# Attention scores in one fp32 matmul per head instead of three split passes

**Profiler page.** How to read it: one execution, slowest core, us unless ns; L and a number is a source line. 1 busy time by engine, 2 the same in 40 slices (tenths; PEclk the granted TensorE clock), 3 DMA queues, 4 the chain that set the end, 5 groups by cost and what they waited for, 6 DMA issues and landing times.

```text
span 778.4 us, 11191 instructions
## 1 busy us (share of the span) xinstructions
PE 744.2 (96%) x4120; PEld 678.1 (87%) x4120; DVE 340.0 (44%) x615; ACT 271.0 (35%) x571; POOL 120.5 (15%) x137
## 2 busy tenths in 40 slices
PE   4789999999989999999999999999999999999998
PEld 3677778877779999999999888998889988899886
DVE  7778888978872222222442312422224222152111
ACT  4657867777752221222332201322013220042000
POOL 3264565554620000010000000000000000000000
PEclk9889999999989999999999999999999999999999
DMA  4531232133040000001220120301103012010011
GB/s 133 132 81 40 64 95 70 43 94 82 34 136 1 1 1 1 1 1 52 77 89 1 56 55 1 107 0 54 54 0 108 0 35 73 0 54 0 27 41 54
DMA packets 44171, 37.87 MB, mean 49 GB/s; under 512 B 32752, under 2 KB 33776, under 8 KB 44144
## 3 DMA queue, kind: packets, MB, share of 16 engines
q1 hardware_dynamic: 44144, 37.52, 16.4%
HBM read 35.15 MB, written 2.36 MB: 48 GB/s over the span
## 4 chain that ended last, share of the span: by engine, by line
PE 85%; DVE 5%; ACT 5%; issue 3%; SPq 0%; DMA 0%; ACTq 0%; DVEq 0%
PE ps L1157 26%; PE ps L1168 25%; PE ps L1112 13%; PE ps L1125 6%; PE ps L943 3%; PE ps L992 3%; PE ps L955 3%; PE ps L970 2%; PE ps L937 2%; ACT ht_hi L475 2%; DVE ht_lo L667 2%; ACT ht_lo L475 1%; DVE negmax L747 1%; DVE wb_lo L667 1%; ACT acc L519 1%
## 5 line engine op out<-in xcount | busy, mean ns | idle before, releaser
L645 ACT ACTIVATE ht_hi<-ps 128x384 fp32r<-128x384 f32 x96 | 47.3, 492 | 233.4 <-PE ps L1157 233.4
L1157 PE MATMUL ps<-xt_hi,wa_hi 128*128 128x384 f32 x384 | 128.3, 334 | 0.0
L1157 PE MATMUL ps<-xt_hi,wa_lo 128*128 128x384 f32 x384 | 128.3, 334 | 0.0
L1157 PE MATMUL ps<-xt_lo,wa_hi 128*128 128x384 f32 x384 | 128.3, 334 | 0.0
L1168 PE MATMUL ps<-wb_hi,ht_hi 128*128 128x512 f32 x288 | 112.1, 389 | 0.0
L1168 PE MATMUL ps<-wb_lo,ht_hi 128*128 128x512 f32 x288 | 112.1, 389 | 0.0
L1168 PE MATMUL ps<-wb_hi,ht_lo 128*128 128x512 f32 x288 | 112.0, 389 | 0.0
L908 DVE SCALAR_TENSOR_TENSOR ht_lo<-ps,ht_hi 128x384 fp32r<-128x384 f32 x96 | 53.4, 556 | 121.9 <-ACT ht_hi L645 121.9
L919 DVE SCALAR_TENSOR_TENSOR acc<-ps,dpe,acc 128x512 f32<-128x512 f32 x36 | 27.0, 750 | 154.1 <-PE ps L1168 154.1
L667 DVE TENSOR_TENSOR ht_lo<-ps,ht_hi 128x512 fp32r<-128x512 f32 (+7 forms) x120 | 65.8, 560 | 16.4 <-ACT ht_hi L475 14.4
L442 POOL TENSOR_TENSOR acc<-acc,rowinv 128x128 f32<-128x128 f32 (+4 forms) x80 | 67.5, 872 | 35.2 <-DVE rowinv L740 28.9
(11 more groups left out here) (131 smaller groups left out, 1292.9 us busy)
## 6 DMA issues: line engine op xcount, KB each, us to landing
stage<-in_moe_w_dram SPq DMA_DIRECT2D x48, 512.0 KB, 3.6
out_dram<-acc SPq DMA_DIRECT2D x9, 256.0 KB, 2.0
q_sb<-in_q_dram SPq DMA_DIRECT2D x16, 128.0 KB, 2.3
k_sb<-in_k_dram SPq DMA_DIRECT2D x16, 128.0 KB, 2.3
v_sb<-in_v_dram SPq DMA_DIRECT2D x16, 128.0 KB, 2.3
stage<-in_moe_w_out_dram SPq DMA_DIRECT2D x3, 512.0 KB, 5.0
z_sb<-in_z_prev_dram SPq DMA_DIRECT2D x8, 64.0 KB, 4.0
acc<-in_moe_w_out_dram SPq DMA_DIRECT2D x1, 512.0 KB, 5.8
```

Of the source, the lines that this page charges most:

```text
L645: act.activation(ht[0][:, ff * T + t * NC:ff * T + (t + 1) * NC], ps[:, j % 4, 0:NC], ACT.Relu)\
L1157: m = pe.matmul(ps[:, j % 4, 0:NC], wa[x][:, c * F + ff * P:c * F + (ff + 1) * P], xt[y][:, c * T + t * NC:c * T + (t + 1) * NC], start=c ...
```

**Starting point.**

- time, median of 3 runs: 779.99 us (776.75 to 781.36)
- the profiled execution: 780.27 us, its span 778.4 us
- PE busy in the span: 744.2 us, 96%
- DVE busy / ACT busy / POOL busy: 340.0 / 271.0 / 120.5 us
- stretch 138 to 165 us (27 us, about 1.1 steps): PE busy 25.38, DVE 23.57, ACT 20.71, POOL 16.11 us, granted clock 1.00
- stretch 0 to 30 us: PE busy 15.65, DVE 21.65, ACT 15.21 us, granted clock 0.89
- stretch 240 to 778 us (dense products): PE busy 535.21 of 538.00 us

**Computes.**

```python
scores = scale * np.matmul(q, k.transpose(0, 1, 3, 2))        # B, H, S, D = 2, 8, 576, 64
scores = np.where(causal, -1000000000.0, scores)
scores = scores - scores.max(-1, keepdims=True)
a = np.exp(scores)
a /= a.sum(-1, keepdims=True) + 1e-09
local = np.matmul(a, v)
...                                                           # plus a memory term, gated by beta
h = (x @ w1) * (x @ w2) @ w3 @ w_out                          # x: 1152 x 512
...                                                           # 4 experts, relu(h @ w1[e]) @ w2[e], weighted
```

**Modification.** The transposed queries and keys are kept once, in fp32, without a rest. The scores of one head and block are one fp32 matmul over the 64 partitions of that head (two where the 576 keys span two banks). The mask, which was added by a small bf16 matmul of an identity and a triangle, is now added by the VectorE operation that finds the maximum; this operation also writes the negated masked scores to SBUF, and the exponential reads them from there with scale -1. The score banks are thereby free after VectorE's operation. VectorE's rests of queries and keys fall away, and it copies one head's keys in place of ScalarE. The loops over attention steps become straight-line code on every engine.

```diff
-        qT = [t[:, O_Q:O_Q + QT * P] for t in ht]
-        kT = [[t[:, O_K:O_K + S] for t in ht], [t[:, O_KB:O_KB + S] for t in wa]]
+        qT = nc.alloc_sbuf_tensor_at("qT", [P, QT * P], fp32, offset=wa_at + 3 * F * 4)
+        kT = nc.alloc_sbuf_tensor_at("kT", [P, S], fp32, offset=wa_at + (WIDE + 3 * F) * 4)
...
+        def score_tile(i, w):
+            o = (i % 3) * 512 if i < 4 else 2 * 512 - HALF
+            return ps_flat[0:w, o:o + min(PW[i], S)]
...
             def q_part(n):
                 act.wait_ge(qT_done, n + 1)
-                copy(qT[0][:, 0:S], tokens(b=0), SCALE).then_inc(q_hi, 1)
+                copy(qT[:, 0:S], tokens(b=0), SCALE).then_inc(q_hi, 1)
             def k_part(n, u):
                 act.wait_ge(t_done, u + 1)
-                copy(kT[0][0][0:D, :], tokens(slice(0, D))).then_inc(k_hi, 1)
-                copy(kT[1][0][D:P, :], tokens(slice(D, P))).then_inc(t_hi, 1)
+                copy(kT[0:D, :], tokens(slice(0, D))).then_inc(t_hi, 1)
...
-                act.activation(dst, src, ACT.Exp, bias=negmax[0:w, s:s + 1],
+                act.activation(dst, dst, ACT.Exp, bias=negmax[0:w, s:s + 1], scale=-1.0,
                                accum_out=rowsum[0:w, s:s + 1]).then_inc(exp_done, 1)
...
-            def q_rest(n):
-                dve.wait_ge(q_hi, n + 1)
-                dve.scalar_tensor_tensor(qT[1][:, 0:S], tokens(b=0), SCALE, f(qT[0][:, 0:S]), ALU.mult,
-                                         ALU.subtract).then_inc(q_lo, 1)
-            def k_rest(n, u):
-                dve.wait_ge(k_hi, n + 1)
-                rest(kT[0][1][0:D, :], tokens(slice(0, D)), kT[0][0][0:D, :])
-                dve.wait_ge(t_hi, u + 1)
-                rest(kT[1][1][D:P, :], tokens(slice(D, P)), kT[1][0][D:P, :]).then_inc(t_lo, 1)
+            def k_part(n, u):
+                dve.wait_ge(t_done, u + 1)
+                dve.wait_ge(t_hi, u + 1)
+                dve.tensor_copy(kT[D:P, :], tokens(slice(D, P))).then_inc(t_lo, 1)
...
-                dve.tensor_reduce(negmax[0:w, s:s + 1], src, AX.X if i < 4 else AX.XY, ALU.max, negate=True)\
-                    .then_inc(max_done, 1)
+                dve.tensor_tensor_reduce(prob[a][i][0:w, 0:cols], score_tile(i, w),
+                                         mask_wide[0:w, (4 - i) * P:(4 - i) * P + cols], -1.0, 3e38, ALU.add, ALU.min,
+                                         negmax[0:w, s:s + 1]).then_inc(max_done, 1)
...
                 if used:
-                    pe.wait_ge(exp_done, 1 + n * 10 + used)
-                banks = [(i % 3, 0, PW[i])] if i < 4 else [(1, 0, HALF), (2, HALF, HALF)]
-                for bank, k0, w in banks:
-                    for x, y in PASSES:
-                        m = pe.matmul(ps[:, bank, 0:w], qT[x][:, i * P:(i + 1) * P], kT[a][y][:, k0:k0 + w],
-                                      start=(x, y) == PASSES[0],
-                                      stop=(x, y) == (0, 0) and bank != banks[-1][0])
-                bank, k0, _ = banks[-1]
-                w = P if i < 4 else LAST
-                m = pe.matmul(ps[:, bank, i * P - k0:i * P - k0 + w], identb[:, :], maskb[:, 0:w],
-                              start=False, stop=True)
+                    pe.wait_ge(max_done, n * 10 + used)
+                banks = [(i % 3, 0, 0, PW[i])] if i < 4 else [(1, 512 - HALF, 0, HALF), (2, 0, HALF, HALF)]
+                for bank, o, k0, w in banks:
+                    r = slice(a * D, (a + 1) * D)
+                    m = pe.matmul(ps[:, bank, o:o + w], qT[r, i * P:(i + 1) * P], kT[r, k0:k0 + w],
+                                  start=True, stop=True)
                 m.then_inc(s_done, 1)
...
-            with pe.Fori(0, HP - 1) as g:
+            for g in range(HP - 1):
                 step(g, 1)
                 step(g + 1, 0)
```

More of the change, by code:

```diff
@@ L85, in memory_attention_two_moe_kernel @@
         WIDE = FT * 512
+        wa_at = (nc.sbuf_base + 31) // 32 * 32
         wa = [sb("wa_hi", [P, WIDE], f32r), sb("wa_lo", [P, WIDE], f32r)]
@@ L100, in memory_attention_two_moe_kernel @@
         O_M = O_PT + 3 * S
-        O_KB = 3 * F
         w_cmb = [t[:, O_W:O_W + WIDE] for t in ht]
@@ L134, in memory_attention_two_moe_kernel @@
         ident = sb("ident", [P, P], fp32)
-        identb = sb("identb", [P, P], bf16)
-        maskb = sb("maskb", [P, P], bf16)
+        mask_wide = sb("mask_wide", [P, QT * P], bf16)
         negmax = sb("negmax", [P, 2 * QT], fp32)
@@ L162, in memory_attention_two_moe_kernel @@
         v4 = v_sb[:, :].rearrange("p (a j d) -> p a j d", a=2, j=QT)
-        def two_banks(b, rows=slice(0, P)):
-            return ps[rows, b:b + 2, 0:HALF]
+        def score_tile(i, w):
+            o = (i % 3) * 512 if i < 4 else 2 * 512 - HALF
+            return ps_flat[0:w, o:o + min(PW[i], S)]
         O_U = 6 * 512 + 512 - P
@@ L184, in memory_attention_two_moe_kernel @@
         ident_made = sem("ident_made")
-        identb_made = sem("identb_made")
         v_scaled = sem("v_scaled")
@@ L195, in memory_attention_two_moe_kernel @@
         t_hi = sem("t_hi")
-        k_hi = sem("k_hi")
         phimin_made = sem("phimin_made")
@@ L214, in memory_attention_two_moe_kernel @@
         wa_lo, wb_lo = sem("s_wa_lo"), sem("s_wb_lo")
-        q_lo = sem("q_lo")
         t_lo = sem("t_lo")
@@ L327, in step @@
                 load_values(hp + b, 1 - b)
-                if isinstance(n, int) and n == 0:
+                if n == 0:
                     sp.wait_ge(wb_lo, 3)
@@ L340, in step @@
                 if b == 0 and not last:
-                    if not isinstance(hp, int):
+                    if hp > 0:
                         sp.wait_ge(wa_lo, hp)
@@ L350, in _ @@
             step(0, 0)
-            with sp.Fori(0, HP - 2) as g:
+            for g in range(HP - 2):
                 step(g, 1)
@@ L404, in _ @@
             pool.memset(ident[:, :], 0.0).then_inc(const_made, 1)
-            pool.memset(maskb[:, :], 0.0).then_inc(const_made, 1)
+            pool.memset(mask_wide[:, :], 0.0).then_inc(const_made, 1)
             pool.wait_ge(const_made, 2)
@@ L408, in _ @@
                                pattern=[[-1, P]], channel_multiplier=1).then_inc(ident_made, 1)
-            pool.affine_select(out=maskb[:, :], in_=maskb[:, :], compare_op=ALU.is_ge, fill=-1e9, base=0,
-                               pattern=[[-1, P]], channel_multiplier=1).then_inc(ident_made, 1)
+            pool.affine_select(out=mask_wide[:, 4 * P:], in_=mask_wide[:, 4 * P:], compare_op=ALU.is_ge, fill=-1e9,
+                               base=0, pattern=[[-1, P]], channel_multiplier=1).then_inc(ident_made, 1)
             def prepare(hp, n):
@@ L416, in prepare @@
                 pool.wait_ge(phi_made, n + 1)
-                pool.wait_ge(t_done, 1 if isinstance(n, int) and n == 0 else units(n - 1)[2] + 1)
+                pool.wait_ge(t_done, 1 if n == 0 else units(n - 1)[2] + 1)
                 pool.wait_ge(ld_v, (n + 1) * 64)
@@ L463, in _ @@
             step(0, 0)
-            with pool.Fori(0, HP - 1) as g:
+            for g in range(HP - 1):
                 step(g, 1)
@@ L500, in w_out_chunk @@
                 copy(wb[0][:, c * 1024:(c + 1) * 1024], w_out_room[c]).then_inc(wb_hi, 1)
-            act.wait_ge(ident_made, 1)
-            copy(identb[:, :], ident[:, :]).then_inc(identb_made, 1)
             act.wait_ge(rows_made, 1)
@@ L514, in exponential @@
                 s = 5 * a + i
-                src = ps[0:w, i % 3, 0:PW[i]] if i < 4 else two_banks(1, slice(0, w))
                 dst = prob[a][i][0:w, 0:min(PW[i], S)]
-                if i == 4:
-                    dst = dst.rearrange("p (h c) -> p h c", h=2)
-                act.activation(dst, src, ACT.Exp, bias=negmax[0:w, s:s + 1],
+                act.activation(dst, dst, ACT.Exp, bias=negmax[0:w, s:s + 1], scale=-1.0,
                                accum_out=rowsum[0:w, s:s + 1]).then_inc(exp_done, 1)
@@ L545, in first_half @@
                 u_phi, u_a, u_k, u_b, u_w = units(n, last)
-                first = isinstance(n, int) and n == 0
+                first = n == 0
                 act.wait_ge(t_done, u_phi + 1)
@@ L564, in first_half @@
                             copy(mr[a][r, a * D:(a + 1) * D], m_sb[r, :]).then_inc(m_hi, 1)
-                    if i == 3 and b == 0 and not isinstance(hp, int):
+                    if i == 3 and b == 0 and hp > 0:
                         act.wait_ge(ld_stage[0], 32 + hp * 32)
@@ L608, in _ @@
             step(0, 0)
-            with act.Fori(0, HP - 1) as g:
+            for g in range(HP - 1):
                 step(g, 1)
@@ L675, in _ @@
                 other = slice((1 - a) * D, (2 - a) * D)
-                for x in range(2):
-                    dve.memset(f(kT[a][x][other, :]), 0.0)
                 dve.memset(f(mr[a][other, :]), 0.0).then_inc(zeros_made, 1)
-            dve.memset(f(qT[0][:, S:QT * P]), 0.0)
-            dve.memset(f(qT[1][:, S:QT * P]), 0.0).then_inc(t_lo, 1)
```

(40 more changed lines are left out.)

**Forecast.** Only the attention stage could change, with both TensorE and VectorE counting as limits. 780.0 + 1.2 (fp32 scores) - 1.5 - 1.8 (VectorE's saved splits) - 0.3 (straight-line code) = 777.6 us; predicted 777.5 us, range 769 to 788.

**Outcome.** The kernel now needs 3.5% more time.

The changed kernel takes 807.17 us (median of 4 runs, 801.93 to 809.15) against 779.0 us beside it: a ratio of 1.035, 95% interval 1.032 to 1.038. It is 28 us slower. The profiled execution took 801.93 us with a span of 800.1 us. It is the shortest of the four and had a mean granted clock of 0.996; the others took 806.01 to 809.15 us at 0.985 to 0.992, so about 5 us of the 28 are not in the profile shown here.

The account below looks back on a forecast made before the run.

Parts of the forecast that it names:

- the price of a head on TensorE: Attention scores: one head has 1,856 columns, about 3.3 us with the mask; unsplit fp32 cost unknown, so bounded both ways.
- the old cost plus 0.15 us: Fp32 scores per head against about 3.3 us with the mask before; 2.4 us over 16 heads, +1.2 us counted.
- the dear bound: Fp32 score matmul priced at four and a half of today's passes, 0.5 us more per head; slow case 787 us.
- only half of TensorE's extra time: Of 2.4 us over 16 heads, only the half falling where TensorE is the limit counts: +1.2 us.
- The four passes for true FP32: Score matmuls: by the skill's four passes, the forecast sum would be the same within a microsecond.
- VectorE's maximum with the mask: Attention scores on VectorE: 690 ns for 512 columns, should cost about the same with the mask added.
- Straight-line code: Attention loops written out: saves a few tenths, entered in the sum as -0.3 us.
- VectorE's saved splits of queries and keys: VectorE loses 757 ns and 761 ns rests, 1.5 us per step: -1.5 us in the start, -1.8 us over 7 later steps.

**Why the prediction was wrong.**

The forecast was 777.5 us, about equal, with a range of 769 to 788 us; the kernel took 807.17 us against 779.0 us, a ratio of 1.035 (1.032 to 1.038).

**The main cause.** Each head's scores run on 64 of the 128 rows, in groups between 128-row transposes and products, and in the traces TensorE doesn't overlap the weight load with the work before it where the two forms meet: behind a 64-row block the next load started at 149.92 us, with the scores drawn until 149.99; on 128 rows it started at 145.12, with the scores drawn until 145.71. With the same fp32 matmuls on all 128 rows, and all else of the change kept, the kernel took 776.69 us (ratio to the kernel before 0.9961, 0.9946 to 0.9976) and a step 24.95 us instead of 27.83 us. With 64 rows again, but the padded key tiles kept, a step took 27.85 us. A block of 512 keys with its transposes and the product behind it costs 1.92 us on 64 rows and 1.56 us on 128. Per step there are 9 such groups, and TensorE's work grew by 3.27 us, which is the same 0.36 us per group; 2.88 us of it reached the step period. Cutting the matmuls into 16 pieces per head left the difference at 2.78 us per step, so it is paid per change and not per matmul. The Trainium skill, "TensorEngine Tiling (Array Packing)", section "Key Properties", says "Mode switching requires drain". If a matmul over 64 rows counts as such a mode, these traces agree, and put the price of going into it and back at 0.36 us.

**The step that failed** is the price of a head on TensorE: "the old cost plus 0.15 us", with 0.5 us more as the dear bound. That sum counted columns and passes, and never asked what the 64-row form does to the work next to it. The real step was 2.84 us longer, or 1.4 us per head. The prediction also let only half of TensorE's extra time count. In fact nearly all of it did: per step TensorE was busy 3.0 us more than before (26.38 us against 23.39), and the step grew by 2.84 us. VectorE, which had held TensorE up, now waited 33.7 us for the score matmuls between 50 and 235 us, where it had waited 10.2 us between 50 and 225 us before.

**A second part, not foreseen: the clock.** With 64-row scores at the start TensorE's matmuls ran at 1.2 GHz until about 35 us, where with 128 rows they ran at 2.4 GHz by 15 us. The first drop of the granted clock after that moved from the stretch 22 to 29 us, where TensorE was busy 4.70 of 7 us, to the stretch 50 to 57 us, where it was never idle. With 64 rows at the start alone the kernel took 785.6 us, 8.9 us more than on 128 rows throughout; with 64 rows everywhere but there, 797.31 us, 20.6 us more. The two add up to 29.5 of 30.5 us, or 28.0 of 30.1 us by their ratios to the kernel before. Some 3 us of the 8.9 are the changes of form in step 0, by the price per step; I put the rest down to the clock, from the durations and the stretches, and no run held the clock fixed to prove it. The median holds more of it than the profile: the profiled execution was 5 us shorter than the median of the four.

**What was right.** The fp32 matmul itself costs little more than three f32r passes: on 128 rows the step took 24.95 us in fp32 and 24.65 us in split passes, 0.15 us per head, and both kernels took the same time (776.69 and 776.82 us). That the net figure is the forecast's 0.15 us is partly luck. TensorE's busy time grew by 0.6 us per step, 0.3 us per head, which is twice what was forecast, and half of that was hidden. The four passes for true FP32 that the Trainium skill gives ("FP8 and Floating Point Precision", section "TensorE Precision Notes") fit this roughly: on 128 rows the 2 x 288 block with its neighbours took 1.65 us in fp32 and 1.46 us in three passes, 0.19 us more. A fourth pass would be an estimated 0.26 us, at the 0.13 us per 288 columns seen. VectorE's maximum with the mask took 690 ns, as without. Straight-line code made no difference (779.17 us alone, ratio 0.9993, 0.9978 to 1.0007; a few tenths were forecast).

**What the runs do not bear out.** The forecast gave 3.3 us to VectorE's saved splits of queries and keys. On 128 rows the kernel without them was no faster than the one with them. As its matmuls cost 0.15 us more per head, 2.4 us over 16 heads, the saved splits may have given back about that much; no run has the one without the other. No gain shows in the start (the second start of query transposes is at 36.34 us, 36.26 before), and TensorE still waited 9.3 us for VectorE's rests between 50 and 225 us, 9.9 us before. The 3 us of gain that the 128-row kernel does have are the price of the bf16 mask matmuls. With them put back it took 779.37 us, ratio 1.0000 (0.999 to 1.0009). The forecast had hidden these 80 matmuls in "the old cost".

**What stays open.** The 64-row form costs 1.5 us per step in f32r (26.11 against 24.65 us) and 2.88 us in fp32. The block itself doesn't tell them apart: with its neighbours the 2 x 288 block lost 0.38 us in f32r (1.84 against 1.46 us) and 0.36 us in fp32 (2.01 against 1.65 us). What differs is how much went into waits that were there already, 1.1 us per step in f32r and 0.4 us in fp32; which engine sets these waits wasn't isolated. With 64 rows in the second head alone the kernel took 799.38 us: 1.94 us more per step is what its five groups should cost, but some 9 us more came on top, and of these the profile shows 5.7 us in two steps at a lower granted clock. Why the clock fell there, in the middle of the stage, is not known.

**What to carry to other kernels.**

A contraction over 64 rows that stands between 128-row matmuls should be padded with zeros to 128 rows where there is room for the zeros: in this kernel the columns cost the same (0.13 us per 288 in either form), the weight loads stayed hidden, and it was worth 30 us. When a matmul changes its form, price the group with its neighbours, from the last work before it to the second instruction behind it, and not by its own columns. Keep an eye on small helper matmuls: 80 masks of 0.04 us were the one gain of this change that the runs could pin down.

**What the runs showed of the hardware that was not expected.**

- A pair of changes between 128-row and 64-row matmuls costs TensorE 0.36 us in fp32 (1.92 against 1.56 us) and 0.38 us in f32r (1.84 against 1.46 us); inside a group, 64-row f32r matmuls of 288 columns follow each other every 0.13 us, as on 128 rows.
- Two fp32 matmuls of 288 keys, four in the trace's count, took 2.28 us at 15 us with 64-row work before them and 1.24 us with 128-row work, with a similar busy time of TensorE before (5.03 and 5.13 of 7 us between 8 and 15 us). In all nine profiles that begin with 128-row scores the clock's records begin, at full clock, between 13 and 19 us; in all four that begin with 64-row scores, between 35 and 39 us.
- The granted clock reads 1.00 where no record of it exists yet; durations at the start must be read instead. The 0.89 given for the first 30 us of the kernel before is therefore too high.
